# Batch 0 of a three-part network: V spread later, four banks for the forward sums, another order of weight pieces and stores

**Trace summary.** The page is one execution under the profiler, slowest core; times in us unless marked ns, Lnnn a source line. Parts: engine busy times, 40 slices in busy tenths (PEclk is TensorE's granted clock), DMA queues, the critical chain, the costliest instruction groups (busy, mean ns, idle before and its releaser), DMA issues.

```text
span 1487.2 us, 21812 instructions
## 1 busy us (share of the span) xinstructions
PE 1405.3 (94%) x8784; PEld 1232.5 (83%) x8784; DVE 752.3 (51%) x1385; ACT 518.9 (35%) x943; POOL 354.9 (24%) x286
## 2 busy tenths in 40 slices
PE   5755869999999999999999999999999999999998
PEld 1434659989988989989888889999889899898998
DVE  2742356775344356775244366784344434444443
ACT  2114434344344334343344343442441322222222
POOL 2241225553222225442222224542210000000000
PEclk9767879999999999999999999999999999999999
DMA  9935543441333333331323342431320000000000
GB/s 258 235 97 173 168 128 109 124 126 52 97 96 95 115 109 100 107 111 45 119 80 100 103 117 85 127 91 44 122 85 1 29 29 29 29 1 29 22 15 22
DMA packets 85728, 134.76 MB, mean 91 GB/s; under 512 B 10440, under 2 KB 51276, under 8 KB 85484
## 3 DMA queue, kind: packets, MB, share of 16 engines
q1 hardware_dynamic: 78684, 123.73, 27.9%
q10 hardware_dynamic: 6944, 9.64, 2.0%
HBM read 81.95 MB, written 51.38 MB: 90 GB/s over the span
## 4 chain that ended last, share of the span: by engine, by line
PE 91%; DMA 3%; DVE 2%; POOL 2%; ACT 2%; issue 1%; SPq 0%; ACTq 0%; DVEq 0%
PE all_bank L104 15%; PE all_bank L105 15%; PE all_bank L106 15%; PE all_bank L1100 13%; PE all_bank L1101 12%; PE all_bank L1102 12%; PE all_bank L1077 3%; PE all_bank L995 1%; DMA pre_v_raw<-in_moe_V 1%; POOL pre_direct L717 1%; PE all_bank L977 1%; PE all_bank L1116 1%; PE all_bank L1013 1%; PE all_bank L1012 1%; POOL all_w_parts L722 1%
## 5 line engine op out<-in xcount | busy, mean ns | idle before, releaser
L1100 PE MATMUL all_bank<-all_w_parts,all_hidden_hi 128*128 128x256 f32 x1568 | 444.6, 284 | 0.0
L1101 PE MATMUL all_bank<-all_w_parts,all_hidden_lo 128*128 128x256 f32 x1568 | 440.5, 281 | 0.0
L1102 PE MATMUL all_bank<-all_w_parts,all_hidden_hi 128*128 128x256 f32 x1568 | 440.1, 281 | 0.0
L666 ACT ACTIVATE all_hidden_hi<-all_bank 128x512 fp32r<-128x512 f32 (+1 forms) x400 | 235.8, 590 | 535.1 <-PE all_bank L106 534.8
L870 DVE SCALAR_TENSOR_TENSOR all_hidden_lo<-all_bank,all_hidden_hi 128x512 fp32r<-128x512 f32 (+1 forms) x400 | 270.4, 680 | 295.3 <-ACT all_hidden_hi L666 294.2
L104 PE MATMUL all_bank<-all_turned_lo,all_w_parts 128*128 128x512 f32 (+1 forms) x800 | 314.3, 393 | 2.5 <-DVE all_turned_lo L864 2.5
L105 PE MATMUL all_bank<-all_turned_hi,all_w_parts 128*128 128x512 f32 (+1 forms) x800 | 313.9, 392 | 0.0
L106 PE MATMUL all_bank<-all_turned_hi,all_w_parts 128*128 128x512 f32 (+1 forms) x800 | 313.7, 392 | 0.0
L1100 PEld LDWEIGHTS all_bank<-all_w_parts,all_hidden_hi 128*128 128x128 f32 x1568 | 295.4, 188 | 1.4 <-issue 0.3
L1101 PEld LDWEIGHTS all_bank<-all_w_parts,all_hidden_lo 128*128 128x128 f32 x1568 | 295.7, 189 | 0.8
L1102 PEld LDWEIGHTS all_bank<-all_w_parts,all_hidden_hi 128*128 128x128 f32 x1568 | 295.6, 189 | 0.0
(11 more groups left out here) (110 smaller groups left out, 1420.8 us busy)
## 6 DMA issues: line engine op xcount, KB each, us to landing
all_chunks<-tokens_scr SPq DMA_DIRECT2D x24, 512.0 KB, 4.2
out_y<-all_chunks SPq DMA_DIRECT2D x24, 512.0 KB, 3.0
all_in<-in_x SPq DMA_DIRECT2D x42, 224.0 KB, 3.1
a_scr<-all_out SPq DMA_DIRECT2D x42, 224.0 KB, 2.2
all_in<-a_scr SPq DMA_DIRECT2D x42, 224.0 KB, 3.5
c_scr<-all_out SPq DMA_DIRECT2D x42, 224.0 KB, 2.5
all_in<-c_scr SPq DMA_DIRECT2D x42, 224.0 KB, 3.3
tokens_scr<-all_out SPq DMA_DIRECT2D x42, 224.0 KB, 2.2
```

The costliest lines, as they stand in the source:

```text
L666: act.activation(hidden_hi[:, m, 0:w], ring[e % 4][:, 0:w], ACT.Relu).then_inc(hi_done, 1)
L1100: pe.matmul(to, hidden_hi[:, m, token], lo, start=m == 0, stop=False)
L1101: pe.matmul(to, hidden_lo[:, m, token], hi, start=False, stop=False)
L1102: done = pe.matmul(to, hidden_hi[:, m, token], hi, start=False, stop=m == M - 1)
```

**Starting point.**

- time, median of 3: 1488.98 us (1487.53 to 1491.98)
- profiled execution: time, span: 1489.06 us, 1487.2 us
- TensorE busy in the span: 94%
- ScalarE, VectorE, GpSimd busy: 35%, 51%, 24%
- first inverse sums c end near, last c store starts: 54 us, 117.8 us
- batch 0's first and last row item on TensorE, start and end: 124.6 us, 149.4 us
- first chunk's work of block 2 starts (transposes): 157.0 us
- four products of one item on VectorE (L774 to L777), mean ns: 683 + 694 + 693 + 684
- DMA engines' busy share and rate, 40 to 54 us: 0.97, 189 GB/s
- the same, 66 to 80 us and 80 to 100 us: 0.91, 273 GB/s and 0.30, 87 GB/s
- granted TensorE clock, 66 to 80, 80 to 100, 100 to 120 us: 0.92, 0.67, 0.50 of full speed

**Computes.**

```python
def reference(**kwargs):
    X = np.fft.rfft(x, axis=1)                       # block 1: a filter in frequency
    y = np.fft.irfft(X * (filt_r + 1j * filt_i)[None], n=3136, axis=1)
    h = y.transpose(0, 2, 1) @ U @ V                 # block 2: rank 32 mix of tokens
    u = y + h.transpose(0, 2, 1)
    u = u + np.maximum(u @ w_ch1, 0.0) @ w_ch2       # hidden size 1024
    xn = (u - u.mean(-1)) / np.sqrt(u.var(-1) + 1e-6) * g_ln   # block 3
    return u + np.maximum(xn @ w2_ch1, 0.0) @ w2_ch2
```

**Modification.** On TensorE, ScalarE and VectorE the spreading of V moves from between columns and frequencies to between frequencies and rows, and its load goes behind the loads of the first four items and the second half of the filter. The forward sums of the frequencies cycle through four banks instead of two, and TensorE runs them two items ahead of the inverse sums instead of one. ScalarE rounds an item's weight piece ahead of copying that item's inverse sums, not behind it. The SyncE queue issues the stores of the rows in place of the ScalarE queue, and the loads of an item come as its DFT weights first and its data second. The load of the last feed-forward matrix is issued two places later (`p == 10`).

```diff
@@ -305,6 +305,9 @@
...
 
+        def x_bank(i):
+            return bank[(2 + i) % 4]
+
         def piece(m, k, part):
...
@@ -415,19 +418,18 @@
...
                 load_f(0)
+                load_w(1)
+                all_stored(PAIRS)
+                for i in range(4):
+                    load_a(i)
+                    if i >= 2:
+                        load_w(i)
+                load_f(1)
                 sp.dma_start(v_raw[:], V).then_inc(v_loaded, 16)
-                load_w(1)
                 sp.dma_start(gains[:], gain.rearrange("(k p) -> p k", p=128), allow_slow_non_contiguous=True).then_inc(gains_loaded, 16)
-                all_stored(PAIRS)
-                for i in range(2):
+                for i in range(4, PAIRS):
+                    load_w(i)
                     load_a(i)
-                for i in range(PAIRS):
-                    n = PAIRS + i
-                    if i + 2 < PAIRS:
-                        load_w(i + 2)
-                        load_a(i + 2)
-                    if i == 0:
-                        load_f(1)
                     if i == 4:
...
@@ -440,6 +442,8 @@
...
                         load_c(i + A_IN)
+                    sp.wait_ge(rows_copied, i + 1)
+                    sp.dma_start(token_rows[0][i], a_out[n % A_OUT][:]).then_inc(a_out_stored[n % A_OUT], 16)
                 all_stored(3 * PAIRS)
...
@@ -516,7 +520,7 @@
...
                     transform(PLACES * t + p)
-                    if t == 0 and p == 8:
+                    if t == 0 and p == 10:
                         load_late(1)
...
@@ -541,6 +545,19 @@
...
                     act.dma_start(a_columns[0][i], a_out[i % A_OUT][:]).then_inc(a_out_stored[i % A_OUT], 16)
+                for i in range(PAIRS):
+                    n = PAIRS + i
+                    if i >= PAIRS - 8:
+                        m, k = divmod(i - PAIRS + 8, 4)
+                        act.wait_ge(raw_loaded[m], 16)
+                        act.activation(piece(m, k, 0), raw[m][:, k * 512:(k + 1) * 512].rearrange("p (m d) -> p m d", d=D),
+                                       ACT.Copy).then_inc(matrix_rounded, 1)
+                    act.wait_ge(a_out_stored[n % A_OUT], 16 * (n // A_OUT))
+                    act.wait_ge(c_summed, i + 1)
+                    act.activation(a_out[n % A_OUT][:], bank[4 + i % 2][:P, :], ACT.Copy).then_inc(c_copied, 1)
+                    act.wait_ge(c_copied, i + 1)
+                    act.dma_start(c_units[0][i], a_out[n % A_OUT][:].rearrange("p (u d) -> p u d", u=2)).then_inc(a_out_stored[n % A_OUT], 16)
+
                 for k in range(PER_BATCH):
...
@@ -548,18 +565,6 @@
...
                     act.activation(v_tail[:, low, low * REST:(low + 1) * REST], bank[6][:, 0:REST], ACT.Copy).then_inc(v_rounded, 1)
-                for i in range(PAIRS):
-                    n = PAIRS + i
-                    act.wait_ge(a_out_stored[n % A_OUT], 16 * (n // A_OUT))
-                    act.wait_ge(c_summed, i + 1)
-                    act.activation(a_out[n % A_OUT][:], bank[4 + i % 2][:P, :], ACT.Copy).then_inc(c_copied, 1)
-                    act.wait_ge(c_copied, i + 1)
-                    act.dma_start(c_units[0][i], a_out[n % A_OUT][:].rearrange("p (u d) -> p u d", u=2)).then_inc(a_out_stored[n % A_OUT], 16)
-                    if i >= PAIRS - 8:
-                        m, k = divmod(i - PAIRS + 8, 4)
-                        act.wait_ge(raw_loaded[m], 16)
-                        act.activation(piece(m, k, 0), raw[m][:, k * 512:(k + 1) * 512].rearrange("p (m d) -> p m d", d=D),
-                                       ACT.Copy).then_inc(matrix_rounded, 1)
 
...
@@ -575,8 +580,6 @@
...
                     act.activation(a_out[n % A_OUT][:], bank[i % 2][:P, :], ACT.Copy).then_inc(rows_copied, 1)
-                    act.wait_ge(rows_copied, i + 1)
-                    act.dma_start(token_rows[0][i], a_out[n % A_OUT][:]).then_inc(a_out_stored[n % A_OUT], 16)
                 copy_t(0)
...
@@ -793,6 +796,14 @@
...
                                       ALU.subtract).then_inc(g_split, 1)
+                dve.wait_ge(cross_cleared, A_CROSS)
+                for i in range(PAIRS):
+                    h = i // (PAIRS // 2)
+                    dve.wait_ge(a_f_loaded[h], 16 * (4 if h else 9))
+                    wait(dve, c_summed, i - A_DIRECT + 1)
+                    wait(dve, y_ready, i - A_CROSS + 1)
+                    dve.wait_ge(x_summed, i + 1)
+                    multiply(x_bank(i), a_direct[i % A_DIRECT], a_cross[i % A_CROSS], a_f[:, i]).then_inc(multiplied, 1)
                 lower = slice(2 * RANK, 4 * RANK)
...
@@ -802,14 +813,6 @@
...
                     dve.tensor_tensor(to, bank[6][lower, 0:REST], to.bitcast(F32), ALU.subtract).then_inc(v_split, 1)
-                dve.wait_ge(cross_cleared, A_CROSS)
-                for i in range(PAIRS):
-                    h = i // (PAIRS // 2)
-                    dve.wait_ge(a_f_loaded[h], 16 * (4 if h else 9))
-                    wait(dve, c_summed, i - A_DIRECT + 1)
-                    wait(dve, y_ready, i - A_CROSS + 1)
-                    dve.wait_ge(x_summed, i + 1)
-                    multiply(bank[2 + i % 2], a_direct[i % A_DIRECT], a_cross[i % A_CROSS], a_f[:, i]).then_inc(multiplied, 1)
                 for i in range(PAIRS):
...
@@ -968,6 +971,27 @@
...
                     pe.matmul(bank[2 + s][:P, :H * RANK // 2], w_turned[:], u_raw[:, of], start=True, stop=True).then_inc(g_summed, 1)
+                pe.wait_ge(g_split, 2)
+                for i in range(PAIRS + 2):
+                    if i < PAIRS:
+                        n = PAIRS + i
+                        pe.wait_ge(a_in_loaded[n % A_IN], 16 * (n // A_IN + 1))
+                        pe.wait_ge(a_w_loaded[i % A_W], 16 * (i // A_W + 1))
+                        wait(pe, multiplied, i - 3)
+                        if i == 2:
+                            pe.wait_ge(columns_copied, PAIRS)
+                        for u in range(2):
+                            done = pe.matmul(half(x_bank(i)[:Q, :], u), a_w[i % A_W][:P, u, 0:Q], half(a_in[n % A_IN], u),
+                                             start=True, stop=True)
+                        done.then_inc(x_summed, 1)
+                    if i >= 2:
+                        k = i - 2
+                        pe.wait_ge(y_ready, k + 1)
+                        wait(pe, c_copied, k - 1)
+                        for u in range(2):
+                            done = pe.matmul(half(bank[4 + k % 2][:P, :], u), a_w[k % A_W][:, u, Q:W], half(a_direct[k % A_DIRECT], u),
+                                             start=True, stop=True)
+                        done.then_inc(c_summed, 1)
                 pe.wait_ge(const_loaded, 32)
...
@@ -976,25 +1000,6 @@
...
                               start=True, stop=True).then_inc(v_replicated, 1)
-                pe.wait_ge(g_split, 2)
-                for i in range(PAIRS + 1):
-                    if i < PAIRS:
-                        n = PAIRS + i
-                        pe.wait_ge(a_in_loaded[n % A_IN], 16 * (n // A_IN + 1))
-                        pe.wait_ge(a_w_loaded[i % A_W], 16 * (i // A_W + 1))
-                        wait(pe, multiplied, i - 1)
-                        for u in range(2):
-                            done = pe.matmul(half(bank[2 + i % 2][:Q, :], u), a_w[i % A_W][:P, u, 0:Q], half(a_in[n % A_IN], u),
-                                             start=True, stop=True)
-                        done.then_inc(x_summed, 1)
-                    if i:
-                        k = i - 1
-                        pe.wait_ge(y_ready, k + 1)
-                        wait(pe, c_copied, k - 1)
-                        for u in range(2):
-                            done = pe.matmul(half(bank[4 + k % 2][:P, :], u), a_w[k % A_W][:, u, Q:W], half(a_direct[k % A_DIRECT], u),
-                                             start=True, stop=True)
-                        done.then_inc(c_summed, 1)
                 pe.wait_ge(w_4_split, 1)
...
```

**After the run.** Run time went down by 1.7%.

The changed kernel takes 1463.62 us (median of 4, 1462.8 to 1464.32) against 1488.26 us before: ratio 0.983, 95% interval 0.9811 to 0.9849, so 24.6 us faster. The profiled span went from 1487.2 to 1462.5 us.

What follows compares the result with a forecast made beforehand. It took TensorE (94% busy) as the bound behind batch 0, and batch 0 as a chain between engines. Terms: 24 + 7 - 7 - 4 + 3 = 23 us faster, 1489 - 23 = 1466 us, range 1458 to 1475 us.

Steps and rivals of the forecast that it cites:

- The order of the weight pieces: Frequencies of batch 0: with the piece ahead of the copy, eight items go from 6.4 to about 3.3 us, saving about 24 us.
- the new pace: Frequencies: once the circle spans two items, VectorE's four products (2.75 us) should set the pace.
- The earlier start: Start of the frequencies: V's 11.1 us on TensorE go, some 3 us of waiting for data stay, about 7 us won.
- given back to transfers: Frequencies: DMA engines become the limit, with filter half, V and first matrix ahead of item 5; 7 us lost.
- V ahead of the rows: Between frequencies and rows: V's 11 us return, the round trip through DRAM hides some 5 us; 4 us counted as lost.
- the clock might be higher there: V ahead of the rows: a possibly higher clock was the reason to count 4 us lost.
- Row stores on another queue: Rows: ScalarE drops a store issue, 0.4 us with hand-over per circle of two items, 7 x 0.4 = 3 us won.
- everything behind batch 0 as unchanged: Behind batch 0: bound by TensorE, 94% busy, and nothing there changes.
- Two ahead in four banks: Frequencies: sums two items ahead, together with the piece ahead of the copy, make the circle span two items.

**Why the prediction was right, and where only its sum was.**

The time of 1466 us, 23 us faster, was forecast; 1463.6 us, 24.6 us faster, was measured. The main cause is the one named: the order of one ScalarE operation. Moved alone in the kernel before, it won 23.6 us. The closeness of the sum is in part luck, as the terms below show.

- **The order of the weight pieces: right in mechanism and size, 24 us forecast.** ScalarE rounded a weight piece only after it had copied the item's inverse sums, and GpSimd splits that piece ahead of the next item's addition, on which the next inverse sums wait. This made a circle of 6.4 us for each of the last eight items. With the piece ahead of the copy a turn of the circle serves two items. Put back in the changed kernel, it cost 21.2 us (1484.85 us); put alone into the kernel before, it won 23.6 us of that kernel's 1490.7 us, nearly all that the whole change brings. The item then takes 3.2 us, or 2.7 us with the forward sums two ahead (3.3 us was forecast). VectorE's four products, named as the new pace, take 2.85 us an item there, so the circle and VectorE lie close together.
- **The earlier start: forecast 7 us won and 7 us given back to transfers, net nothing.** The first item did start 8.8 us earlier (36.6 against 45.4 us). But TensorE then idled 8.6, 0.7 and 4.3 us for item data, with the DMA engines busy all the time (share 1.04 to 1.05 from 36 to 56 us, 1.08 from 71 to 75.3 us). That this would eat the gain was right; it ate more: with V's work put back in front of the frequencies they started 8.4 us later and still ended 1.1 us earlier. With the piece moved alone, V still in front, the frequencies ended at 93.5 us, with the whole change at 96.4 us.
- **V ahead of the rows: forecast 4 us lost, measured 5.7 us.** The wait between the last inverse sums and the first row grew from 7.5 to 13.2 us. The prediction took 4 and not 6 us because the clock might be higher there, and this step failed: the seven matmuls took 11.1 us in both places, at a granted clock of 0.50 (1.2 GHz). Behind the frequencies the clock had already fallen: four inverse sums took 1.12 us at 88.9 us and 2.05 us at 91.6 us, after TensorE had idled 1.57 us. Start, transfers and this wait together were forecast at 7 - 7 - 4 = 4 us lost, or 3 us won if the transfers would wait with V in front too, as was expected of the kernel with V put back; that kernel is 7.4 us faster (1456.2 us). TensorE's 11 us in front of the frequencies were not lost time: the data of the first items were coming in meanwhile.
- **Row stores on another queue: forecast 3 us won; 3.2 us in the trace.** With the stores put back the same stretch is 3.3 us longer (32.5 against 29.2 us); the time was 1466.7 us, 3.1 us more, but on a chip on which the kernel before was slower too, so the trace and not the time shows this term. Without the issue on ScalarE a circle of two items takes 2.94 us, not 3.5.
- **Missed altogether: the late matrix load two places later, about 5 us.** The prediction took everything behind batch 0 as unchanged, and that step failed: it became 6.4 us shorter. There the SyncE queue stood at a load that waits for VectorE to finish splitting a matrix; a column store behind it in the queue came late, and ScalarE, which reuses the store's buffer, held up TensorE. With the load put back at its old place the kernel took 1469.2 us, 5.6 us more, 4.7 us of it in this stretch of the trace.
- **Two ahead in four banks: alone worth nothing here** (1463.4 us with one ahead). The prediction made it a condition of the opened circle; it is none.

The sum hit in part because the missed late load, 5.6 us won, made up for the underrated cost of V's move, 7.4 instead of 4 us lost: 21 to 24 for the pieces, 5.6 for the late load and 3 for the stores, less 7.4 for V, make 22 to 25 us. The differences of single edits need not add up exactly. The 1.7 us behind batch 0 that the late load doesn't explain are within what single profiled executions differ by. It stays open whether later loads of the two weight matrices would spare the idle time of items 5 and 9, and what the new order of an item's weights and data is worth; neither was tried alone.

**What to carry to other kernels.**

Find the circle that sets the pace and look at where work for another purpose sits in it: an operation that depends on nothing in the circle belongs ahead of the wait, not behind the work that the wait releases. Before moving setup work out of a start, look at whether transfers are under way during it: in the shadow of loads it can be nearly free, as here, and elsewhere it may not be. Read every hunk of a diff for the queue that it stands in, as a load that waits holds up each store behind it.

**What the runs showed of the hardware.**

- TensorE was busy 11.44 of 12 us while spreading V behind the frequencies (fp32 matmuls over 32 of 128 rows), and the granted clock of this stretch was 0.50 (1.2 GHz); in front of the frequencies likewise (10.64 of 11 us at 0.50, in the kernel before). In both places the clock was low when V began: in front TensorE had idled 8.93 us, behind them the last two groups of inverse sums ran at half clock already. It rose in later work: the fp32 sums over 112 and 120 rows reached full clock, four in 1.03 us against 1.91 us. The Trainium skill, TensorE: Matmul & The Clock Gate, section "What's actually happening", says that activity releases the throttle; by busy time alone, these rows do not agree with it. Why is open: no run changed the number of rows.
- A load of 224 KB, issued at 45.16 us in the changed kernel 4 us after a load of 1 MB, took 15.44 us from issue to landing, with the DMA engines' share at 0.98 meanwhile. In the kernel with V in front one of the same size took 2.83 us at 98.49 us, with the share at 0.63.
- Moving the issue of the row stores between the queues left their landing alike: 2.22 us from the SyncE queue (the last store, after) and 2.25 us from the ScalarE queue. The Trainium skill, DMA: Bandwidth & Descriptors, section "Issuing engines are not separate DMA queues", says that spreading the issues over several engines saves only the issuing time on the engines, as the transfers run on the same DMA engines; the trace agrees: the landing stayed alike, and what ScalarE gave up was the issue of 0.32 us, which with its hand-over made a circle of two rows items 3.5 instead of 2.94 us.
